# Fourier mixing: high and low table parts side by side in the sequence step

## The diff under test

Each product of the high folded tokens takes the high and the low table part as one moving operand of 256 columns, and writes 256 columns: the main sum in the first 128, the product with the low table in the other 128. For m = 1 and 2 the low tokens times the high table follow with 128 columns, added to the main half. A group now fills two banks, and the two halves of every output are added at evacuation: ScalarE copies the main half in two pieces of 256 columns, and VectorE subtracts and then adds the other half, in pieces of 256 columns. The banks of the sequence step and of the channel step are dealt out anew, with waits for their earlier users.

```diff
--- before.py
+++ after.py
@@ -143,7 +143,8 @@
           for n, x in enumerate(("hi", "lo"))]
     tok1 = [at(f"tok1_{x}", R_T + n * 6144, [P, NC, T1], F32R) for n, x in enumerate(("hi", "lo"))]
     tok2 = [at(f"tok2_{x}", R_T + 12288 + n * 6144, [P, 2, S], F32R) for n, x in enumerate(("hi", "lo"))]
-    seq = [at(f"seq_{x}", R_T + n * 10240, [P, 2 * NQ * P], F32R) for n, x in enumerate(("hi", "lo"))]
+    seq_both = at("seq_both", R_T, [P, 2, 2560], F32R)[:, :, 0:2 * NQ * P]
+    seq = [seq_both[:, n] for n in range(2)]
 
     h = [at(f"h_{x}", R_H + n * 18432, [P, 12, TOK], F32R) for n, x in enumerate(("hi", "lo"))]
     UT = [at(f"UT_{x}", (R_A, R_A + 40640)[n], [P, NM, NQ * P], F32R) for n, x in enumerate(("hi", "lo"))]
@@ -235,8 +236,9 @@
     TR_BANK = [[BANK[6], BANK[7], BANK[1]], [BANK[5], BANK[6], BANK[5]], [BANK[5], BANK[6], BANK[0]]]
     TR_BANK += [[BANK[0], BANK[2], BANK[3]]] * 3 + [[BANK[5], BANK[6], BANK[3]], [BANK[0], BANK[2], BANK[3]]]
     H_BANK = [BANK[1], BANK[5], BANK[6]]
-    S1_BANK = [[BANK[0], BANK[2], BANK[3]], [BANK[3], BANK[0], BANK[2]]]
-    R_BANK = [[BANK[5], BANK[6], BANK[7], BANK[4]], [BANK[7], BANK[4], BANK[5], BANK[6]]]
+    S1_BANK = [[(BANK[0], BANK[1]), (BANK[2], BANK[4]), (BANK[3], BANK[7])],
+               [(BANK[3], BANK[1]), (BANK[0], BANK[5]), (BANK[2], BANK[6])]]
+    R_BANK = [[BANK[5], BANK[6], BANK[4], BANK[7]], [BANK[7], BANK[4], BANK[5], BANK[6]]]
 
     ea_d = nc.dram_tensor("ea_scratch", [NC, H, CH], F32, kind="Internal").ap()
     back_d = [nc.dram_tensor(f"back_scratch{b}", [P + 1, 2 * DM], F32, kind="Internal").ap() for b in range(B)]
@@ -260,6 +262,7 @@
     st_ea, st_out = sem("st_ea"), sem("st_out")
     st_x2 = [sem("st_x2_0"), sem("st_x2_1")]
 
+    Upart_done = sem("Upart_done")
     gate_step, reset_ready, ea_ready, ah_done, ab_hi = (
         sem("gate_step"), sem("reset_ready"), sem("ea_ready"), sem("ah_done"), sem("ab_hi"))
     const_ready, mask_done, rl_ready, zero_ready, ab_zero = (
@@ -316,6 +319,14 @@
             return BANK[(0, 2, 7)[n % TPB]][:, 0:DM]
         return BANK[(7, 4)[n % 2]][:, 0:DM]
 
+
+    def wide_bank(b, m, i):
+
+        both = S1_BANK[b][m][i].rearrange("p (q x t) -> p q x t", q=2, x=2)
+        return both[:, :, 0], both[:, :, 1]
+
+    def pair_of(t):
+        return t.rearrange("p (q t) -> p q t", q=2)
 
     def kw_count(n):
         return 10 * (n // 12) + min(n % 12 + 1, 10)
@@ -783,33 +794,40 @@
                     pe.wait_ge(eohi_done, folded_count(b, m))
                     pe.wait_ge(eolo_done, folded_count(b, m))
                     if b == 1 and m == ORDER[0]:
-                        pe.wait_ge(Ulo_done, NM)
-                    bank = S1_BANK[b][m]
+                        pe.wait_ge(Ulo_done, 2 * NM)
                     for q in range(NQ):
-                        if m == 0:
-                            todo = [(em[:, PLACE[q], sine].rearrange("p h k -> p (h k)"), sine, wx)
-                                    for sine in range(2) for wx in range(2)]
-                        else:
-                            todo = [(eo[yx][:, PLACE[q], m - 1], m - 1, wx) for yx, wx in ((0, 0), (0, 1), (1, 0))]
-                        for i, (left, sine, wx) in enumerate(todo):
+                        if q == 2 and b == 0 and m == 2:
+                            pe.wait_ge(o_done, 3 * TPB)
+                        if q == 2 and b == 0 and m == 1:
+                            pe.wait_ge(o_done, 3 * TPB - 1)
+                        if q == 2 and b == 1:
+                            pe.wait_ge(hlo_done, FBASE[NBLK + 2] - (2, 1, 0)[m])
+                        out_ = S1_BANK[b][m][q // 2][:, q % 2 * 2 * P:(q % 2 + 1) * 2 * P]
+                        for sine in range(2) if m == 0 else (m - 1,):
+                            left = em[:, PLACE[q], sine].rearrange("p h k -> p (h k)") if m == 0 else eo[0][:, PLACE[q], sine]
                             first = (NQ * sine + q) * P
-                            mm = pe.matmul(bank[:, q * P:(q + 1) * P], left, seq[wx][:, first:first + P],
-                                           start=(i == 0), stop=(i == len(todo) - 1), skip_group_check=True)
+                            mm = pe.matmul(out_, left, seq_both[:, :, first:first + P], start=(m > 0 or sine == 0),
+                                           stop=(m == 0 and sine == 1), skip_group_check=True)
+                        if m > 0:
+                            mm = pe.matmul(out_[:, 0:P], eo[1][:, PLACE[q], m - 1], seq[0][:, first:first + P],
+                                           start=False, stop=True, skip_group_check=True)
                     mm.then_inc(s1_done, 1)
 
             def channel_dft(b):
 
                 for q, m in [(q, m) for m in ORDER for q in range(NQ)]:
                     if m == ORDER[0]:
-                        if b == 0 and q == 2:
-                            pe.wait_ge(o_done, 3 * TPB)
+                        if q == 3 and b == 0:
+                            pe.wait_ge(Ulo_done, 2 * NTH[2])
+                        if q == 3 and b == 1:
+                            pe.wait_ge(Ulo_done, 2 * (NM + NTH[2]))
                         if b == 1 and q == 0:
                             pe.wait_ge(o_done, 5 * TPB)
                             pe.wait_ge(r_done, NC)
                         if b == 1 and q == 2:
                             pe.wait_ge(hlo_done, FBASE[NBLK + 2])
                     if q == 0:
-                        pe.wait_ge(Ulo_done, NM * b + NTH[m])
+                        pe.wait_ge(Ulo_done, 2 * (NM * b + NTH[m]))
                     terms = ((0, 0), (0, 1), (1, 0)) if m > 0 else ((0, 0), (0, 1))
                     for i, (ux, wx) in enumerate(terms):
                         mm = pe.matmul(R_BANK[b][q][:, 0:DMX], UT[ux][:, m, q * P:(q + 1) * P],
@@ -1063,7 +1081,9 @@
                 rows_ = 64 if m == 0 else P
                 act.wait_ge(s1_done, NM * b + NTH[m])
                 act.wait_ge(eolo_done, folded_count(b, ORDER[-1]))
-                act.activation(UT[0][0:rows_, m], S1_BANK[b][m][0:rows_, :], ACT.Copy).then_inc(Uhi_done, 1)
+                for i in range(2):
+                    act.activation(pair_of(UT[0][0:rows_, m, 2 * P * i:2 * P * (i + 1)]), wide_bank(b, m, i)[0][0:rows_],
+                                   ACT.Copy).then_inc(Upart_done, 1)
 
             def deviations(b):
                 act.wait_ge(ln_step, LN_STEPS * b + 2 * NC)
@@ -1407,15 +1427,28 @@
             turned_lo(2)
             output_tile(5)
             def U_lo(b, m):
-                dve.wait_ge(Uhi_done, NM * b + NTH[m])
-                bank = S1_BANK[b][m]
-                if m == 0:
-                    low = UT[0][64:P, 0]
-                    dve.tensor_tensor(low, bank[0:64, :], f32(UT[0][0:64, 0]), ALU.subtract).then_inc(tail_step, 1)
-                    dve.wait_ge(tail_step, b + 1)
-                    dve.tensor_tensor(low, bank[64:P, :], f32(low), ALU.add).then_inc(Ulo_done, 1)
-                else:
-                    dve.tensor_tensor(UT[1][:, m], bank, f32(UT[0][:, m]), ALU.subtract).then_inc(Ulo_done, 1)
+                for i in range(2):
+                    dve.wait_ge(Upart_done, 2 * (NM * b + NTH[m] - 1) + i + 1)
+                    main, rest_ = wide_bank(b, m, i)
+                    cols = slice(2 * P * i, 2 * P * (i + 1))
+                    rows_ = 64 if m == 0 else P
+                    dve.tensor_tensor(pair_of(UT[1][0:rows_, m, cols]), main[0:rows_],
+                                      pair_of(f32(UT[0][0:rows_, m, cols])), ALU.subtract).then_inc(tail_step, 1)
+                for i in range(2):
+                    main, rest_ = wide_bank(b, m, i)
+                    cols = slice(2 * P * i, 2 * P * (i + 1))
+                    dve.wait_ge(tail_step, 8 * b + 2 * NTH[m] - 1 + i)
+                    if m == 0:
+                        dve.tensor_tensor(pair_of(UT[0][64:P, 0, cols]), rest_[0:64], pair_of(f32(UT[1][0:64, 0, cols])),
+                                          ALU.add).then_inc(tail_step, 1)
+                    else:
+                        dve.tensor_tensor(pair_of(UT[1][:, m, cols]), rest_, pair_of(f32(UT[1][:, m, cols])),
+                                          ALU.add).then_inc(Ulo_done, 1)
+                for i in range(2 if m == 0 else 0):
+                    cols = slice(2 * P * i, 2 * P * (i + 1))
+                    dve.wait_ge(tail_step, 8 * b + 7 + i)
+                    dve.tensor_tensor(pair_of(UT[0][64:P, 0, cols]), wide_bank(b, m, i)[0][64:P],
+                                      pair_of(f32(UT[0][64:P, 0, cols])), ALU.add).then_inc(Ulo_done, 1)
 
             def mixed(b, jp):
```

## What the kernel has to compute

```python
def _moe2_ref(x, w_ch1, w_ch2) -> np.ndarray:
    X = np.fft.fft(x, axis=1)
    X = np.fft.fft(X, axis=2)
    mixed = np.real(X).astype(np.float32)
    u = x + mixed
    mu = np.mean(u, axis=-1, keepdims=True)
    var = np.mean((u - mu) ** 2, axis=-1, keepdims=True)
    un = (u - mu) / np.sqrt(var + 1e-06)
    ch = np.maximum(un @ w_ch1, 0.0) @ w_ch2
    return (u + ch).astype(np.float32)
```

## Baseline

| what | value |
|---|---|
| median time of 3 runs | 371.87 us |
| time of the profiled execution | 371.51 us |
| its span | 369.6 us |
| TensorE busy with matmuls | 361.9 us (98%) |
| VectorE busy | 190.3 us (51%) |
| ScalarE busy | 155.4 us (42%) |
| GpSimd busy | 129.6 us (35%) |
| mean granted TensorE clock | 0.999 |

### One profiled run, no edit

One profiled execution on the slowest core, in us unless ns is written; L12 is line 12 of the kernel. 1 busy time (PEld: TensorE's weight loads), 2 busy tenths in 40 slices (PEclk: granted clock), 3 DMA queues, 4 the chain that ended last, 5 costly groups with the idle time before them and its releaser, 6 DMA issues.

```text
span 369.6 us, 6184 instructions
## 1 busy us (share of the span) xinstructions
PE 361.9 (98%) x2371; PEld 351.2 (95%) x2371; DVE 190.3 (51%) x403; ACT 155.4 (42%) x325; POOL 129.6 (35%) x128
## 2 busy tenths in 40 slices
PE   8999999999999999999999999999999999999996
PEld 3888998999999999999999999999999999999996
DVE  7878754555254252155942486357935484331321
ACT  5678798879563241012431144415305202320310
POOL 6348788978987000010055100725315000000000
PEclk9999999999999999999999999999999999999999
DMA  7978899752443000022041100623050001001001
GB/s 157 255 182 221 236 308 283 217 153 64 137 119 116 20 0 0 20 55 92 3 114 66 54 0 17 217 73 140 2 177 28 28 3 53 2 18 37 0 20 35
DMA packets 18752, 34.36 MB, mean 93 GB/s; under 512 B 2636, under 2 KB 7892, under 8 KB 18724
## 3 DMA queue, kind: packets, MB, share of 16 engines
q1 hardware_dynamic: 17652, 32.40, 30.9%
q0 software_dynamic: 352, 1.31, 1.3%
q10 hardware_dynamic: 720, 0.27, 0.3%
HBM read 29.35 MB, written 4.62 MB: 92 GB/s over the span
## 4 chain that ended last, share of the span: by engine, by line
PE 86%; ACT 3%; issue 3%; POOL 2%; DVE 1%; ACTq 0%; POOLq 0%; DVEq 0%
PE ps L713 31%; PE ps L690 25%; PE ps L693 4%; PE ps L692 4%; PE ps L572 4%; PE ps L648 3%; PE ps L815 3%; PE ps L626 3%; PE ps L796 2%; PE ps L666 2%; PE ps L557 2%; PE ps L548 1%; PE ps L582 1%; PE ps L545 1%; PE ps L528 1%
## 5 line engine op out<-in xcount | busy, mean ns | idle before, releaser
L1010 ACT ACTIVATE h_hi<-ps 128x384 fp32r<-128x384 f32 x88 | 43.2, 491 | 115.6 <-PE ps L693 115.5
L1262 DVE SCALAR_TENSOR_TENSOR h_lo<-ps,h_hi 128x384 fp32r<-128x384 f32 x88 | 48.7, 555 | 55.2 <-ACT h_hi L1010 54.7
L1268 DVE TENSOR_TENSOR xt<-ps,xt 128x320 f32<-128x320 f32 x24 | 11.8, 490 | 65.6 <-PE ps L713 65.6
L713 PE MATMUL ps<-ch_hi,h_hi 128*128 128x320 f32 x144 | 45.1, 313 | 0.0
L713 PE MATMUL ps<-ch_hi,h_lo 128*128 128x320 f32 x144 | 44.5, 309 | 0.0
L713 PE MATMUL ps<-ch_lo,h_hi 128*128 128x320 f32 x144 | 44.5, 309 | 0.0
L713 PE MATMUL ps<-m_hi,h_hi 128*128 128x320 f32 x120 | 37.4, 312 | 0.0
L713 PE MATMUL ps<-m_hi,h_lo 128*128 128x320 f32 x120 | 37.1, 309 | 0.0
L713 PE MATMUL ps<-m_lo,h_hi 128*128 128x320 f32 x120 | 37.1, 309 | 0.0
L690 PE MATMUL ps<-uT_hi,ch_hi 128*128 128x384 f32 x96 | 32.5, 338 | 0.3 <-DVE xt L1431 0.3
L690 PE MATMUL ps<-uT_lo,ch_hi 128*128 128x384 f32 x96 | 32.1, 335 | 0.0
(11 more groups left out here) (172 smaller groups left out, 889.0 us busy)
## 6 DMA issues: line engine op xcount, KB each, us to landing
ch_raw<-in_ch SPq DMA_DIRECT2D x11, 384.0 KB, 6.0
vk<-in_vk SPq DMA_DIRECT2D x12, 328.0 KB, 4.6
raw<-in_kq SPq DMA_DIRECT2D x16, 240.0 KB, 3.7
m_raw<-in_m SPq DMA_DIRECT2D x11, 320.0 KB, 4.4
kq<-in_kq SPq DMA_DIRECT2D x16, 192.0 KB, 4.8
og<-in_o SPq DMA_DIRECT2D x12, 160.0 KB, 4.9
x_scratch<-xt SPq DMA_DIRECT2D x12, 160.0 KB, 1.9
out<-xt SPq DMA_DIRECT2D x12, 160.0 KB, 1.8
```

What stands on the lines that cost most here:

```text
L713: mm = pe.matmul(bank, h[hx][:, f, i * P:(i + 1) * P], w[wx][:, f], start=(f == 0 and hx == 0 and wx == 0), stop=(f == FCH[k] - 1 and hx = ...
L1010: act.activation(h[0][:, f], h_bank(k, f), ACT.Relu).then_inc(hhi_done, 1)
L1262: dve.scalar_tensor_tensor(out=h[1][:, f], in0=h_bank(k, f), scalar=0.0, in1=f32(h[0][:, f]), op0=ALU.max, op1=ALU.subtract).then_inc(hlo_ ...
L1268: dve.tensor_tensor(xt[:, tile], o_bank(n), xt[:, tile], ALU.add).then_inc(o_done, 1)
```

## Expected

TensorE was taken to bound the kernel before, VectorE's evacuation to become the longest chain after. Channel step's end near 8.85 us against 9.21 saves 0.35 to 0.4 us a batch, 0.75 us for both: 371.1 us, range 370.4 to 372.0.

## Timing with the edit

The changed kernel takes 369.21 us (median of 5 runs, 368.71 to 369.77), the kernel before, run beside it, 371.78 us (median of 5). The span of the profiled execution goes from 369.6 to 366.9 us, at a granted clock of 1.0 in both.

The account below looks back on a forecast made before the run.

Parts of the forecast that it names:

- TensorE bounds both steps before the change: Sequence and channel steps, batch 0: TensorE runs without a gap, 4.41 us plus 4.80 us, 9.21 us; batch 1 alike.
- The products take 2.8 us in place of 4.4: Sequence step: 24 products remain, 0.92 us each for m = 1 and 2, 0.95 us for m = 0; 1.6 us less.
- The first evacuation starts 1.5 us after the step begins: Evacuation in the sequence step: VectorE's chain of pieces starts 1.5 us after that step begins.
- VectorE's 14 pieces take 5.7 us and 0.3 us of gaps, and end at 7.5 us: Evacuation: 14 pieces at 0.41 us each plus gaps form the longest chain, ending 7.5 us after the sequence step begins.
- TensorE waits before the channel step, in its last quarter of m = 1, and before m = 0: Channel step: m = 1 starts near 3.4 us, its last quarter awaits m = 2's evacuation, m = 0 awaits VectorE's end.
- The gain is 0.35 to 0.4 us a batch: Both steps: the channel step ends near 8.85 us against 9.21 us; 0.75 us less for both batches.
- the same sum: Channel step's end: VectorE's end at 7.5 us, 0.16 us of hand-over and 8 products of 0.15 us, near 8.85 us.
- the hand-over of 0.16 us: Between VectorE's end and the m = 0 channel products: 0.16 us, the figure read for the hand-over to ScalarE before.
- The transfer of the end of the channel step to the end of the kernel: Behind the channel step: everything follows from its end and shifts with it, 0.75 us for both batches.
- The strongest way to slower: Evacuation: VectorE's pieces cost 0.48 us each, chain ends a microsecond later, TensorE stands longer before m = 0, about 373.0 us.

## Afterwards

### Why the prediction was wrong

**Main cause.** The kernel became 2.6 us faster because TensorE, which went through both Fourier steps (the sequence step, then the channel step) without a gap, has 24 products to issue in the sequence step of each batch instead of 40, and because VectorE's longer evacuation still fits behind them. With the 256-column products cut into two of 128 again, and the new banks, waits and evacuation pieces kept, the kernel took 371.63 us, and both steps 9.21 us as before, against 7.82 us with the change.

**TensorE bounds both steps before the change: right.** For each batch 40 products at 0.11 us and 32 at 0.15 us made 9.21 us. In the changed kernel TensorE works through 7.82 us with only one short wait.

**The products take 2.8 us in place of 4.4: right.** A pair of 256 and 128 columns took 0.23 us, the estimate to the hundredth. With the additions of the other half left out, so that the channel step did not wait, the sequence step took 2.80 us (203.23 to 206.03). A product of 256 columns costs hardly more than one of 128, 0.126 us against 0.11, and that is where the change earns: the 8 products of group m = 0 took 1.01 us there (205.02 to 206.03). The Trainium skill, "TensorE: Matmul & The Clock Gate", section "LDWEIGHTS (loading the stationary operand)", puts a weight load at its columns divided by 1.2 in ns, 107 ns for 128 columns. The spacing of 0.11 us for narrow products agrees with that; that the load is what sets it was not tested by itself.

**The first evacuation starts 1.5 us after the step begins: right.** It was 1.49 us (202.64 to 204.13).

**VectorE's 14 pieces take 5.7 us and 0.3 us of gaps, and end at 7.5 us: wrong, and this is the step that failed.** A piece is one VectorE instruction on 256 columns. The duration of one was forecast right, 0.41 us against 0.415 measured. But durations were added up, with a gap behind each, where the engine overlaps them: in groups m = 1 and 2 the pieces start 0.33 us apart, in m = 0 0.39 us on average, and all 14 take 4.98 us, 0.36 each. The chain ends at 6.47 us, 1.0 us before the forecast, and that is what the forecast gain lacks for each batch (1.39 us against 0.36). Two pieces that need nothing from each other were put side by side in the program (the first subtraction, the second subtraction, then the first addition), so that each wait was met before it was reached. With a wait for the piece before put in front of every piece, the same 14 took 6.93 us, 0.50 each, both steps 9.77 us, and the kernel 372.98 us, slower than before the change. So the added waits cost 3.8 us, more than the whole gain. Two things are in that cost: behind one wait a piece starts 0.45 to 0.46 us after the one before it, behind two waits 0.53 us. The forecast of 0.43 us a piece is near the price behind one wait, which the changed kernel's pieces do not pay, since none of them waits for the piece just before it.

**TensorE waits before the channel step, in its last quarter of m = 1, and before m = 0: one of three.** The first was forecast to end at 3.4 us and ended at 2.96; with the additions left out it vanishes, and both steps take 7.54 us, so it costs 0.28 us. The other two did not come: VectorE's last piece ended at 209.11, the weights that need it were loaded at 209.16, and their product began at 209.25, 0.15 us behind the one before it. They stand just beyond the edge: with a wait added in front of every piece, TensorE was idle there for 0.44 and 0.45 us.

**The gain is 0.35 to 0.4 us a batch: wrong by that term.** With the chain ending at 6.47 us and not 7.5, the same sum gives 6.47 + 0.16 + 8 x 0.15 = 7.83 us; measured 7.82. That it fits to the hundredth is partly luck. The sum takes VectorE to hold TensorE up before m = 0, and it did not; and the hand-over of 0.16 us, read between TensorE and ScalarE, was 0.05 us between VectorE and TensorE (209.11 to 209.16). TensorE's own sum is 2.80 us for the sequence step, 0.26 us for its one wait and 4.74 us for the 32 products as they ran without a wait: 7.80 us. The transfer of the end of the channel step to the end of the kernel held: 2.74 us less in the two stretches, 2.7 us less span.

**The strongest way to slower (0.48 us a piece, about 373.0 us)** had the right price and consequences for another kernel, without naming what would make the pieces so dear: with a wait for its predecessor in front of each piece it was 0.50 us, and the kernel took 372.98 us. The changed kernel does not have those waits.

### What to carry to other kernels

A chain of small VectorE instructions is to be priced from start to start, not by the duration of one: for the same instruction of 0.415 to 0.425 us it was 0.33 us where it did not have to wait for its predecessor, 0.45 to 0.46 us where it did behind one wait, and 0.53 us behind two. When an evacuation is split, it follows that the pieces are best ordered so that a dependent pair has an independent piece between it; another order of the pieces was not run. And where TensorE issues many products of 128 columns one after the other, two that share their weights are nearly worth one: 0.126 us for 256 columns against 0.22 us, as long as the longer evacuation still ends in time.

### What the runs showed of the hardware

The overlap on VectorE depends on where the operands lie. In groups m = 1 and 2 a pair of pieces begins 0.08 to 0.09 us before the pair ahead of it has ended (205.46 against 205.55). In m = 0 it begins only after the end: 206.79 + 0.74 = 207.53, and the next starts at 207.56; 208.31, and the next at 208.34. At the first of these the output moves from partitions 0 to 63 to partitions 64 to 127, at the second both inputs do, the one in PSUM and the one in SBUF. The Trainium skill, "VectorE: DVE Perf Modes", section "Two Vector instructions with no wait between them", states that an instruction is held until the earlier ones have finished when its output or an input starts in another group of 32 partitions than that of the last instruction which wrote or read the same memory. This trace agrees, with 0.03 us of gap in place of 0.08 us of overlap; no run changed the partitions alone.

The same page's section "The DRAIN you can't avoid" states that the next instruction does not start until the pipe is empty, adds that one which is not held starts earlier, and reports that eight copies took as long with a semaphore after each as with one after the last. The overlap of 0.08 us agrees with the addition. The report on the copies does not carry over to these pieces: here waits between them took the 14 from 4.98 to 6.93 us, and the measurement decides.

A wait has a price of its own. Behind one wait for its predecessor a piece started 0.03 to 0.04 us after the predecessor's end, behind two waits in a row 0.10 us after it (with a wait added in front of every piece, 205.38 to 205.42 and 206.37 to 206.47).
